# A decayed attention on one core: the 64-column operands made stationary, two to a pass of the array, with the output turned

## The chip, the cores and the metric

The kernel runs on 1 core of one Trainium2 chip. The metric is the device time of one execution in microseconds (us), as the median of several runs. The kernel before takes 961.24 us (3 runs, 960.85 to 963.16).

A core has five engines that run their own instruction streams and wait for each other by semaphores: TensorE (PE in the profile: it loads a stationary operand, then moves another through it, and writes into the banks of PSUM), VectorE (DVE), ScalarE (ACT), GpSimd (POOL) and SyncE (SP, which here only starts loads). Partitions are the 128 lanes of the on-chip memories. Granted clock is the share of TensorE's full clock that it gets.

## The reference

Three stages in a row, all float32. The first is an attention with a decaying state, for 4 batches, 8 heads, 768 tokens and 64 columns per head:

```python
gamma = 1.0 - 2.0 ** (-5.0 - np.arange(H))
for t in range(S):
    state = gamma * state + einsum('bhd,bhe->bhde', k[:, :, t], v[:, :, t])
    y[:, :, t] = scale * einsum('bhd,bhde->bhe', q[:, :, t], state)
```

Its output, 3072 rows of 512, goes through two mixtures of experts. In each a router (rows times a 512 x 8 matrix) picks one of eight experts per row, and the row goes through that expert's two weight matrices (512 x 1024, relu, 1024 x 512) and is scaled by the router's probability. The first router also adds a bias by a row's modality; the second mixture multiplies by a sigmoid gate.

## The kernel before

**Tiles.** The attention is done in 24 tiles of 128 tokens: 6 chunks of the sequence (`C`), and in each the 4 batches (`B`). A tile `t = c * B + b` covers all 8 heads, as 4 pairs of heads: the 64 columns of two heads fill 128 partitions. Within a tile the recurrence is a matrix product; from one chunk to the next a state per batch is carried, 128 x 128 per pair, of which only the two 64 x 64 blocks on the diagonal are not zero.

**The steps of a tile on TensorE.** All operands are plain float32. The order is written out by hand in `tile` (L372), two tiles behind for the router and one for the attention:
- `scores` (L307): keys times queries for each head, the contraction over the 64 partitions of its head; written to two banks.
- `turn_x` (L355), of the tile two before: four 128 x 128 transposes of the finished rows `x_sb`, because the router needs the rows' columns on the partitions.
- `attend` (L320), of the tile before, first part: the output rows. For each pair the decayed queries `qd_sb` are stationary and the state moves through (L332), then for each head the masked scores `at_sb` are stationary and its 64 columns of values move through (L335), added to the same 64 columns of the bank. Tokens are on the partitions of the output.
- `attend`, second part (L344): the state's update, decayed keys `kd_sb` (128 columns, a pair) stationary, the pair's 128 columns of values moving. Not done in the last chunk.
- `route_x` (L364), of the tile two before: the router's four products, `xT` stationary, 8 columns of weights moving (L351).

**The other engines.** VectorE (`weigh`, `move_state`, `add_bias`, L818 to L856) multiplies the keys by their decay, masks the scores, decays the state (L842) and adds the update, of which it reads the two diagonal blocks (L848), then adds the bias to the logits. ScalarE (L533 to L569) copies the output rows from their bank to `x_sb` (L549), starts their store to the memory tensor `x_rows` (L551), and copies the turned tile to `xT` (L540). GpSimd (`decay_q`, L679) multiplies the queries by their decay; it waits for the product two tiles before. SP loads each tile's operands (L257), 1 MB at a time, into one of four buffers as soon as that batch's state update of the chunk before is done (L268).

**What follows.** When the last logits are there, VectorE works out the routing of all 3072 rows, weights are loaded, and rows are gathered from `x_rows` by GpSimd's indirect DMA (L715), which waits for all stores (L756), as ScalarE (L584) and VectorE (L1046) do before they split the first weights. The two mixtures take up the rest of the time and are not touched by the change.

Of the kernel before, what the change touches and what calls it, by code (L numbers as in the profile page):

```python
# [9 lines left out]
ACT = mybir.ActivationFunctionType  # L10
ALU = mybir.AluOpType
AXX = mybir.AxisListType.X

P = 128
B, H, S, D = 4, 8, 768, 64
C = S // P
NT = B * C
PAIRS = H // 2
DM = H * D
E, FF = 8, 1024  # L20
KD, KF = DM // P, FF // P
NB = NT + E - 1
CH = 1024
NCH = KD * FF // CH + KF * DM // CH
CH1 = KD * FF // CH
# [10 lines left out]

DECAY_COLS = {"mask": H * P, "qdec": PAIRS * P, "kdec": H, "sdec": PAIRS}
FIXED_COLS = {"ident": P, "from": P, "ones": P, "lane": P, "block": NBE, "expert": E,
# [16 lines left out]
def program(nc, qkv, decay, fixed, gates, modality, bias, weights, out):  # L55
    ctx = ExitStack()
    with ctx:
# [3 lines left out]
        def sem(name):  # L61
            return ctx.enter_context(nc.semaphore(name))


        x_rows = nc.dram_tensor("x_rows", (NT * P, DM), F32, kind="Internal").ap()
        y_rows = nc.dram_tensor("y_rows", (NT * P, DM), F32, kind="Internal").ap()

# [85 lines left out]
        early = stacked(lo_at, top)  # L153
        decay_sb = early("decay_sb", [P, DECAY_N])
        qkv_sb = early("qkv_sb", [P, B, 4, DM])
        qd_sb = early("qd_sb", [P, 2, PAIRS, P])
        kd_sb = early("kd_sb", [P, 2, DM])
        at_sb = early("at_sb", [P, 2, H, P])
        state = early("state", [P, B, PAIRS, P])
        state_d = early("state_d", [P, PAIRS, P])  # L160
        x_sb = early("x_sb", [P, 2, DM])
        xT = early("xT", [P, DM])

        def dec(name):
            a, b = DECAY_AT[name]
# [6 lines left out]
        ident = fix("ident")  # L172


        ps = ctx.enter_context(nc.psum_tensor("ps", [P, 8, 512], F32))
        A_BANK, Y_BANK, S_BANK, XT_BANK, LG_BANK = 0, 3, 4, 5, 6
        PRE_BANK, TOT_BANK, SLOT_BANK = 0, 1, 2
        H_BANK, HT_BANK, X_BANK, O_BANK, YT_BANK, LG2_BANK = 0, 2, 4, 5, 6, 7
        STILL_BANK = 7
# [5 lines left out]
        gates_in = sem("gates_in")  # L185
# [8 lines left out]
        y_ready = sem("y_ready")  # L194
        upd_ready = sem("upd_ready")
        state_ready = sem("state_ready")
        x_ready = sem("x_ready")
        x_out = [sem(f"x_out{i}") for i in range(2)]
        xT_turned = sem("xT_turned")
        xT_ready = sem("xT_ready")  # L200
        lg_ready = sem("lg_ready")
        lg_added = sem("lg_added")
        dve_step = sem("dve_step")
# [36 lines left out]
        def wait(eng, s, n):  # L240

            if not (isinstance(n, int) and n <= 0):
                eng.wait_ge(s, n)  # L243
# [57 lines left out]
        def _(pe):  # L301
# [5 lines left out]
            def scores(c, b):  # L307
# [3 lines left out]
                wait(pe, at_ready, t)  # L311
                for p in range(PAIRS):
                    for hh in range(2):
# [6 lines left out]
            def attend(c, b):  # L320

                t = c * B + b
                pe.wait_ge(at_ready, t + 1)
                pe.wait_ge(qd_ready, t + 1)
                fresh = isinstance(c, int) and c == 0
                if not fresh:
                    pe.wait_ge(state_ready, t - (B - 1))
                wait(pe, x_ready, t)
                for p in range(PAIRS):
                    cols = slice(p * P, (p + 1) * P)  # L330
                    if not fresh:
                        pe.matmul(ps[:, Y_BANK, cols], qd_sb[:, b % 2, p], state[:, b, p], start=True, stop=False)  # L332
                    for hh in range(2):
                        h = 2 * p + hh
                        mm = pe.matmul(ps[:, Y_BANK, h * D:(h + 1) * D], at_sb[:, b % 2, h],  # L335
                                       qkv_sb[:, b, 2, h * D:(h + 1) * D], start=fresh, stop=(fresh or hh == 1))
                mm.then_inc(y_ready, 1)
                if is_last(c):
                    return
                pe.wait_ge(kd_ready, t + 1)  # L340
                wait(pe, state_ready, t)
                for p in range(PAIRS):
                    cols = slice(p * P, (p + 1) * P)
                    mm = pe.matmul(ps[:, S_BANK, cols], kd_sb[:, b % 2, cols], qkv_sb[:, b, 2, cols],  # L344
                                   start=True, stop=True)
                mm.then_inc(upd_ready, 1)

            def router(bank, turned, cols):

                for k in range(KD):  # L350
                    mm = pe.matmul(ps[:, bank, 0:cols.stop - cols.start], turned[:, k * P:(k + 1) * P],  # L351
                                   gates_sb[:, k, cols], start=(k == 0), stop=(k == KD - 1))
                return mm

            def turn_x(c, b):  # L355
                t = c * B + b
                pe.wait_ge(x_ready, t + 1)
                if isinstance(t, int) and t == 0:
                    pe.wait_ge(ident_in, 16)
                for k in range(KD):  # L360
                    mm = pe.transpose(ps[:, XT_BANK, k * P:(k + 1) * P], x_sb[:, b % 2, k * P:(k + 1) * P], ident)
                mm.then_inc(xT_turned, 1)

            def route_x(c, b):  # L364
                t = c * B + b
                pe.wait_ge(xT_ready, t + 1)
                wait(pe, lg_added, t)
                if isinstance(t, int) and t == 0:
                    pe.wait_ge(gates_in, 16)
                router(LG_BANK, xT, slice(0, E)).then_inc(lg_ready, 1)  # L370

            def tile(c, b):  # L372

                first = isinstance(c, int) and c == 0
                scores(c, b)
                if first:
                    keep_clock(WARM_FIRST[b])
                c1, b1 = (c, b - 1) if b >= 1 else (c - 1, B - 1)
                c2, b2 = (c, b - 2) if b >= 2 else (c - 1, b + B - 2)
                if not (first and b < 2):  # L380
                    turn_x(c2, b2)
                if not (first and b < 1):
                    attend(c1, b1)
                if not (first and b < 2):
                    route_x(c2, b2)

            pe.wait_ge(still_ready, 1)
            keep_clock(WARM_START)
# [4 lines left out]
                    tile(c, b)  # L393
            for b in range(B):
                tile(C - 1, b)
            turn_x(C - 1, B - 2)
            attend(C - 1, B - 1)
            route_x(C - 1, B - 2)
            turn_x(C - 1, B - 1)
            route_x(C - 1, B - 1)  # L400

            def route(m, tiles):

# [130 lines left out]
        def _(act):  # L534
            act.dma_start(fixed_sb[:, 0:P], fixed[:, 0:P]).then_inc(ident_in, 16)

            def turned_x(c, b):
                t = c * B + b
                act.wait_ge(xT_turned, t + 1)
                nc.scalar.activation(xT, ps[:, XT_BANK], ACT.Copy).then_inc(xT_ready, 1)  # L540

            def keep_x(c, b):

                t = c * B + b
                act.wait_ge(y_ready, t + 1)

                half = b // 2
                wait(act, x_out[b % 2], (c * (B // 2) + half) * 16)
                nc.scalar.activation(x_sb[:, b % 2], ps[:, Y_BANK], ACT.Copy).then_inc(x_ready, 1)  # L549
                act.wait_ge(x_ready, t + 1)  # L550
                act.dma_start(x_rows[at(c * P + b * S, P)], x_sb[:, b % 2]).then_inc(x_out[b % 2], 16)  # L551

            def tile(c, b):
                first = isinstance(c, int) and c == 0
                c1, b1 = (c, b - 1) if b >= 1 else (c - 1, B - 1)
                c2, b2 = (c, b - 2) if b >= 2 else (c - 1, b + B - 2)
                if not (first and b < 2):
                    turned_x(c2, b2)
                if not (first and b < 1):
                    keep_x(c1, b1)  # L560

            for b in range(B):
                tile(0, b)
            with act.Fori(1, C) as c:
                for b in range(B):
                    tile(c, b)
            turned_x(C - 1, B - 2)
            keep_x(C - 1, B - 1)
            turned_x(C - 1, B - 1)  # L569

            def exps(m, tiles):
                act.wait_ge(shifted, m + 1)
# [212 lines left out]
        def _(dve):  # L785
# [50 lines left out]
            def move_state(c, b):  # L836
                t = c * B + b
                dve.wait_ge(y_ready, t + 1)
                wait(dve, state_ready, t)
                if isinstance(t, int) and t == 0:  # L840
                    dve.wait_ge(state_zero, 1)
                v.tensor_tensor(state_d, state[:, b], dec("sdec").unsqueeze(2).broadcast_to([P, PAIRS, P]), ALU.mult)\  # L842
                 .then_inc(shifted_state, 1)
                dve.wait_ge(shifted_state, t + 1)
                dve.wait_ge(upd_ready, t + 1)
                for hh in range(2):
                    r = slice(hh * D, (hh + 1) * D)
                    ins = v.tensor_tensor(state[r, b, :, r], state_d[r, :, r],  # L848
                                          ps[r, S_BANK].rearrange("p (a n) -> p a n", n=P)[:, :, r], ALU.add)
                ins.then_inc(state_ready, 1)  # L850

            def add_bias(c, b):
# [264 lines left out]
```

## Time and profile before

| | |
|---|---|
| runs, median (lowest to highest) | 961.24 us (960.85 to 963.16) |
| profiled execution, span | 961.7 us |
| attention, until the last logits | about 152.5 us |
| routing of the first mixture, until its first expert product | about 31 us |
| busy TensorE, VectorE, ScalarE, GpSimd | 907.4, 327.9, 310.7, 451.9 us |

The span is the time between the first and the last instruction of one profiled execution; it lies between the lowest and the highest of the runs, and no other time of that execution is listed.

How to read it: in the rows further down, PE is a matmul and PEld a weight load, which overlap each other. A row of a timeline has a start, a length, the engine, the line of the kernel, the operation, the output and its inputs, the shape, and how many instructions in a row were merged into it; in brackets how long the engine had been idle before, and who ended that. 128*128 is the size of the stationary operand (partitions * columns), 128x64 the moving one.

### The profile page before, as it was taken

The numbers are of one execution on the slowest core, as the hardware profiler recorded it, in microseconds if no ns is written. First come the engines' busy times: TensorE is split into PE (matmuls) and PEld (weight loads), VectorE is DVE, ScalarE is ACT, GpSimd is POOL, SyncE is SP. The second block draws the span as 40 slices with busy tenths as digits, with TensorE's granted clock in tenths as the row PEclk, the third lists the DMA queues.
The fourth block names the chain that finished last, engine by engine and source line by source line (L and its number), as shares of the span: only waits on it lengthen the run. The fifth ranks groups of instructions, "written<-read, shape, count | busy, mean of one in ns | idle before, by whom it ended". The sixth has DMA issues, their size and how long they took to land. (4 is left out here: it accounts for less than half of the span.)

```text
span 961.7 us, 18400 instructions
## 1 busy us (share of the span) xinstructions
PE 907.4 (94%) x5117; PEld 757.2 (79%) x5118; DVE 327.9 (34%) x445; ACT 310.7 (32%) x548; POOL 451.9 (47%) x438
## 2 busy tenths in 40 slices
PE   8999997689999999999999966999999999999993
PEld 5999994568888888888888734888888888888883
DVE  4655536770000015100002577035510367342500
ACT  1211121233443343434343302233333333333331
POOL 5222222353445345534454633455655566565653
PEclk9999998589999999999999977999999999999997
DMA  8666531671011014310111315143531356252300
GB/s 309 228 216 215 206 130 44 235 234 35 33 44 44 24 42 138 107 33 33 44 41 45 118 43 176 47 131 120 151 106 36 95 162 188 75 151 69 99 32 21
DMA packets 29249, 103.35 MB, mean 107 GB/s; under 512 B 5242, under 2 KB 5402, under 8 KB 26672
## 3 DMA queue, kind: packets, MB, share of 16 engines
q1 hardware_dynamic: 16416, 71.51, 22.8%
q0 software_dynamic: 9216, 25.26, 7.8%
q10 hardware_dynamic: 3600, 6.36, 2.0%
q8 instruction: 10, 0.16, 0.1%
q14 instruction: 7, 0.06, 0.0%
HBM read 87.38 MB, written 20.45 MB: 112 GB/s over the span
## 5 line engine op out<-in xcount | busy, mean ns | idle before, releaser
L1039 DVE CAST w_hi<-stage 128x1024 f32 (+1 forms) x84 | 74.3, 884 | 490.3 <-PE ps L447 417.6
L471 PE MATMUL ps<-w_hi,h_hi 128*128 x432 | 176.3, 408 | 5.8 <-POOL h_lo L728 5.5
L471 PE MATMUL ps<-w_lo,h_hi 128*128 x432 | 171.5, 397 | 0.0
L471 PE MATMUL ps<-w_hi,h_lo 128*128 x432 | 171.5, 397 | 0.0
L721 POOL TENSOR_TENSOR x_lo<-x_full,x_hi 128x512 fp32r<-128x512 f32 x58 | 76.6, 1320 | 192.2 <-ACT x_full L594 192.1
L447 PE MATMUL ps<-w_hi,x_hi 128*128 x432 | 143.3, 413 | 1.9 <-ACT x_hi L593 1.7
L1041 DVE TENSOR_TENSOR w_lo<-stage,w_hi 128x1024 f32 (+1 forms) x88 | 138.8, 1580 | 11.1 <-DVE w_hi L1039 1.7
L447 PE MATMUL ps<-w_hi,x_lo 128*128 x432 | 138.7, 402 | 3.4 <-POOL x_lo L721 3.4
L447 PE MATMUL ps<-w_lo,x_hi 128*128 x432 | 138.5, 402 | 0.0
L728 POOL TENSOR_TENSOR h_lo<-h_full,h_hi 128x512 fp32r<-128x512 f32 x108 | 137.7, 1302 | 1.1
L598 ACT ACTIVATE h_sb<-ps 128x1024 f32<-128x1024 f32 x54 | 55.4, 1026 | 214.8 <-PE ps L447 214.8
L622 ACT ACTIVATE y_sb<-ps,gate_of 128x512 f32<-128x512 f32 x54 | 37.2, 688 | 232.5 <-PE ps L471 232.5
L447 PEld LDWEIGHTS ps<-w_hi,x_lo 128*128 128x128 f32 x432 | 82.4, 192 | 25.0 <-POOL x_lo L721 5.5
L471 PEld LDWEIGHTS ps<-w_hi,h_hi 128*128 128x128 f32 x432 | 82.2, 190 | 23.7 <-issue 6.7
L447 PEld LDWEIGHTS ps<-w_lo,x_hi 128*128 128x128 f32 x432 | 83.0, 192 | 19.9
L471 PEld LDWEIGHTS ps<-w_hi,h_lo 128*128 128x128 f32 x432 | 82.0, 190 | 19.2
L471 PEld LDWEIGHTS ps<-w_lo,h_hi 128*128 128x128 f32 x432 | 82.3, 191 | 16.9
L447 PEld LDWEIGHTS ps<-w_hi,x_hi 128*128 128x128 f32 x432 | 79.1, 193 | 18.2 <-issue 3.1
L683 POOL TENSOR_TENSOR qd_sb<-qkv_sb,decay_sb 128x512 f32<-128x512 f32 x24 | 41.2, 1716 | 94.3 <-PE ps L335 81.3
L605 ACT ACTIVATE h_full<-ps 128x512 f32<-128x512 f32 x108 | 65.0, 602 | 10.7 <-PE ps L455 10.7
L606 ACT ACTIVATE h_hi<-ps 128x512 fp32r<-128x512 f32 x108 | 65.7, 609 | 0.0
L739 POOL DMA_INDIRECT out<-y_sb,scatter_idx x28 | 36.0, 1286 | 50.5 <-ACT y_sb L622 39.9
(147 smaller groups left out, 1066.3 us busy)
## 6 DMA issues: line engine op xcount, KB each, us to landing
stage<-weights SPq DMA_DIRECT2D x88, 512.0 KB, 4.1
qkv_sb<-qkv SPq DMA_DIRECT2D x20, 1024.0 KB, 5.1
x_rows<-x_sb ACTq DMA_DIRECT2D x24, 256.0 KB, 2.4
qkv_sb<-qkv SPq DMA_DIRECT2D x4, 768.0 KB, 4.6
decay_sb<-decay SPq DMA_DIRECT2D x1, 774.0 KB, 8.5
xg<-y_rows,gather_idx POOLq DMA_INDIRECT x31, 3.5
xg<-x_rows,gather_idx POOLq DMA_INDIRECT x29, 3.4
out<-y_sb,scatter_idx POOLq DMA_INDIRECT x28, 2.8
```

The source lines that it names most:

```text
L447: mm = pe.matmul(ps[:, H_BANK + n], x[:, k * P:(k + 1) * P], w[:, bass.ds(off + (k * FF + n * 512), 512)], start=(k == 0 and first), stop= ...
L471: mm = pe.matmul(ps[:, O_BANK], h[:, f * P:(f + 1) * P], w[:, bass.ds(off + (KD * FF + f * DM), DM)], start=(f == 0 and first), stop=(f == ...
L598: nc.scalar.activation(h_sb[:], ps[:, H_BANK:H_BANK + 2].rearrange("p a n -> p (a n)"), ACT.Relu)\
L605: nc.scalar.activation(h_full[:, cols], ps[:, HT_BANK + i], ACT.Copy)
L606: nc.scalar.activation(h_hi[:, cols], ps[:, HT_BANK + i], ACT.Copy).then_inc(hhi_ready[m], 1)
L622: nc.scalar.activation(y_sb[:], ps[:, O_BANK], ACT.Copy, scale=gate_of[:, m, at(j)]).then_inc(o_ready[m], 1)
L683: nc.gpsimd.tensor_tensor(qd_sb[:, b % 2].rearrange("p a n -> p (a n)"), qkv_sb[:, b, 0], dec("qdec"), ALU.mult).then_inc(qd_ready, 1)
L721: nc.gpsimd.tensor_tensor(x_lo[:], x_full[:], x_hi[:].bitcast(F32), ALU.subtract)\
L728: nc.gpsimd.tensor_tensor(h_lo[:, cols], h_full[:, cols], h_hi[:, cols].bitcast(F32), ALU.subtract).then_inc(hlo_ready[m], 1)
L739: pool.indirect_dma_start(target, bass.IndirectOffsetOnAxis(ap=scatter_idx[:], axis=0), y_sb[:], None, bounds_check=bound, oob_is_err=Fals ...
L1039: v.tensor_copy(w_hi[:, cols], raw).then_inc(whi_ready, 1)
L1041: v.tensor_tensor(w_lo[:, cols], raw, w_hi[:, cols].bitcast(F32), ALU.subtract).then_inc(w_ready, 1)
```

## The change

- Output: where queries and masked scores were stationary, now the state and the values are, one head's 64 columns at a time, and the decayed queries and masked scores move, 128 columns each. Head 0 of a pair goes to partitions 0 to 63 of the bank, head 1 to partitions 64 to 127 (`HALVES`). The output comes out turned: columns on the partitions, tokens along the bank.
- Update: decayed keys stationary per head (64 columns), the head's 64 columns of values moving, into the two halves of the partitions; only the diagonal blocks are computed, and they lie side by side in the bank.
- The turned output is what the router needs, so it is copied to `xT`, now two buffers, and `route_x` comes before `turn_x`. The four transposes turn `xT` back into rows, which are copied to `x_sb` and stored.

```diff
+HALVES = (slice(0, D), slice(D, 2 * D))
...
-        xT = early("xT", [P, DM])
+        xT = early("xT", [P, 2, DM])
...
-                wait(pe, x_ready, t)
+                wait(pe, xT_kept, t)
                 for p in range(PAIRS):
                     cols = slice(p * P, (p + 1) * P)
                     if not fresh:
-                        pe.matmul(ps[:, Y_BANK, cols], qd_sb[:, b % 2, p], state[:, b, p], start=True, stop=False)
-                    for hh in range(2):
+                        for r in HALVES:
+                            pe.matmul(ps[r, Y_BANK, cols], state[:, b, p, r], qd_sb[:, b % 2, p], start=True, stop=False)
+                    for hh, r in enumerate(HALVES):
                         h = 2 * p + hh
-                        mm = pe.matmul(ps[:, Y_BANK, h * D:(h + 1) * D], at_sb[:, b % 2, h],
-                                       qkv_sb[:, b, 2, h * D:(h + 1) * D], start=fresh, stop=(fresh or hh == 1))
+                        mm = pe.matmul(ps[r, Y_BANK, cols], qkv_sb[:, b, 2, h * D:(h + 1) * D], at_sb[:, b % 2, h],
+                                       start=fresh, stop=True)
                 mm.then_inc(y_ready, 1)
...
                 for p in range(PAIRS):
-                    cols = slice(p * P, (p + 1) * P)
-                    mm = pe.matmul(ps[:, S_BANK, cols], kd_sb[:, b % 2, cols], qkv_sb[:, b, 2, cols],
-                                   start=True, stop=True)
+                    for hh, r in enumerate(HALVES):
+                        of = slice((2 * p + hh) * D, (2 * p + hh + 1) * D)
+                        mm = pe.matmul(ps[r, S_BANK, p * D:(p + 1) * D], kd_sb[:, b % 2, of], qkv_sb[:, b, 2, of],
+                                       start=True, stop=True)
                 mm.then_inc(upd_ready, 1)
...
+            def route_x(c, b):
+                t = c * B + b
+                pe.wait_ge(xT_kept, t + 1)
+                wait(pe, lg_added, t)
...
+                router(LG_BANK, xT[:, b % 2], slice(0, E)).then_inc(lg_ready, 1)
+
             def turn_x(c, b):
                 t = c * B + b
-                pe.wait_ge(x_ready, t + 1)
+                wait(pe, x_kept, t)
...
                 for k in range(KD):
-                    mm = pe.transpose(ps[:, XT_BANK, k * P:(k + 1) * P], x_sb[:, b % 2, k * P:(k + 1) * P], ident)
-                mm.then_inc(xT_turned, 1)
...
+                    mm = pe.transpose(ps[:, X_ROWS_BANK, k * P:(k + 1) * P], xT[:, b % 2, k * P:(k + 1) * P], ident)
+                mm.then_inc(rows_turned, 1)
...
                 if not (first and b < 2):
+                    route_x(c2, b2)
                     turn_x(c2, b2)
                 if not (first and b < 1):
                     attend(c1, b1)
-                if not (first and b < 2):
-                    route_x(c2, b2)
...
-            turn_x(C - 1, B - 2)
             attend(C - 1, B - 1)
             route_x(C - 1, B - 2)
+            turn_x(C - 1, B - 2)
+            route_x(C - 1, B - 1)
             turn_x(C - 1, B - 1)
-            route_x(C - 1, B - 1)
...
+            def keep_turned(c, b):
 
                 t = c * B + b
                 act.wait_ge(y_ready, t + 1)
+                wait(act, rows_turned, t - 1)
+                nc.scalar.activation(xT[:, b % 2], ps[:, Y_BANK], ACT.Copy).then_inc(xT_kept, 1)
+
+            def keep_x(c, b):
+
+                t = c * B + b
+                act.wait_ge(rows_turned, t + 1)
 
                 half = b // 2
                 wait(act, x_out[b % 2], (c * (B // 2) + half) * 16)
-                nc.scalar.activation(x_sb[:, b % 2], ps[:, Y_BANK], ACT.Copy).then_inc(x_ready, 1)
-                act.wait_ge(x_ready, t + 1)
+                nc.scalar.activation(x_sb[:, b % 2], ps[:, X_ROWS_BANK], ACT.Copy).then_inc(x_kept, 1)
+                act.wait_ge(x_kept, t + 1)
                 act.dma_start(x_rows[at(c * P + b * S, P)], x_sb[:, b % 2]).then_inc(x_out[b % 2], 16)
...
-                    turned_x(c2, b2)
+                    keep_x(c2, b2)
                 if not (first and b < 1):
-                    keep_x(c1, b1)
+                    keep_turned(c1, b1)
...
-            turned_x(C - 1, B - 2)
+            keep_turned(C - 1, B - 1)
+            keep_x(C - 1, B - 2)
             keep_x(C - 1, B - 1)
-            turned_x(C - 1, B - 1)
...
-                for hh in range(2):
-                    r = slice(hh * D, (hh + 1) * D)
+                for r in HALVES:
                     ins = v.tensor_tensor(state[r, b, :, r], state_d[r, :, r],
-                                          ps[r, S_BANK].rearrange("p (a n) -> p a n", n=P)[:, :, r], ALU.add)
+                                          ps[r, S_BANK, 0:PAIRS * D].rearrange("p (a n) -> p a n", n=D), ALU.add)
```

## Rows read from the trace of the kernel before

**Rows 1.** The page, busy time of TensorE and its granted clock in 40 slices.

```profile
PE 907.4 (94%) x5117; PEld 757.2 (79%) x5118; DVE 327.9 (34%) x445; ACT 310.7 (32%) x548; POOL 451.9 (47%) x438
...
PE   8999997689999999999999966999999999999993
...
PEclk9999998589999999999999977999999999999997
```

**Rows 2.** Busy time by stretch: start:end, length, each engine, clock, DMA, GB/s.

```profile
27.76:130.51 102.75, 102.75 (x1021) 100.35 (x1020) 60.70 (x119) 20.31 (x34) 30.14 (x18) 1.00 0.59 210
```

**Rows 3.** Waits from 27.76 to 148 us: total, times, longest.

```profile
POOL qd_sb L683 <- PE ps L335: 76.0, 18, 4.3
ACT xT L540 <- PE ps L361: 54.1, 21, 2.8
ACT x_sb L549 <- PE ps L335: 41.9, 20, 2.1
...
DVE state L848 <- PE ps L344: 5.1, 17, 0.3
```

**Rows 4.** Timeline of the weight loads of one tile.

```profile
80.27 0.97 PEld L344 LDWEIGHTS ps<-qkv_sb,kd_sb 128*128 128x128 f32 x8
81.16 0.97 PEld L351 LDWEIGHTS ps<-gates_sb,xT 128*128 128x128 f32 x8
82.16 0.97 PEld L315 LDWEIGHTS ps<-qkv_sb 64*128 64x128 f32 x16
83.25 0.42 PEld L361 LDWEIGHTS ps<-fixed_sb,x_sb 128*128 128x128 f32 x4
83.64 0.30 PEld L332 LDWEIGHTS ps<-state,qd_sb 128*128 128x128 f32 x2
83.86 0.53 PEld L335 LDWEIGHTS ps<-qkv_sb,at_sb 128*128 128x128 f32 x4
...
86.31 0.41 PEld L344 LDWEIGHTS ps<-qkv_sb,kd_sb 128*128 128x128 f32 x3
```

**Rows 5.** Durations in ns, min/median/max, of matmuls by line, in that tile.

```profile
L351 PE MATMUL ps<-gates_sb,xT x8: 175/256/256, 81.3 to 82.0; 128*128 128x8 f32 x8
...
L335 PE MATMUL ps<-qkv_sb,at_sb x19: 222/275/275, 80.0 to 86.3; 128*128 128x64 f32 x19
...
L344 PE MATMUL ps<-qkv_sb,kd_sb x9: 275/275/328, 80.3 to 86.4; 128*128 128x128 f32 x9
```

**Rows 6.** The other engines in that tile: timeline, and its row of stretches.

```profile
80.61 0.60 ACT L549 ACTIVATE x_sb<-ps 128x512 f32<-128x512 f32 x1 [2.12 <-PE ps L335]
...
83.37 1.29 DVE L831 TENSOR_TENSOR at_sb<-ps,decay_sb 128x512 f32<-128x512 f32 x2
...
83.94 0.60 ACT L540 ACTIVATE xT<-ps 128x512 f32<-128x512 f32 x1 [2.73 <-PE ps L361]
...
80.27:86.31 6.04, 6.04 (x62) 5.90 (x61) 3.62 (x7) 1.20 (x2) 1.79 (x1) 1.00 0.63 217
```

**Rows 7.** Timeline of VectorE and TensorE in the first tiles.

```profile
18.21 0.18 DVE L801 TENSOR_SCALAR r_i<-mod_sb 128x24 int32<-128x24 int32 x1
...
20.34 0.06 DVE L814 MEMSET r_nb<- 128x1 f32 x1
...
22.61 1.16 PE L315 MATMUL ps<-qkv_sb 64*128 64x128 f32 x16 [0.23 <-DVE at_sb L831]
```

**Rows 8.** Timeline of the last tile's weight loads, and the first gather.

```profile
149.03 0.97 PEld L351 LDWEIGHTS ps<-gates_sb,xT 128*128 128x128 f32 x8
149.93 0.42 PEld L361 LDWEIGHTS ps<-fixed_sb,x_sb 128*128 128x128 f32 x4
151.28 0.97 PEld L351 LDWEIGHTS ps<-gates_sb,xT 128*128 128x128 f32 x8 [0.93 <-ACT xT L540]
...
176.15 2.15 POOL L715 DMA_INDIRECT xg<-x_rows,gather_idx  x1 [0.89 <-POOL gather_idx L712]
```

More of the change, by code:

```diff
@@ L175, in program @@
         ps = ctx.enter_context(nc.psum_tensor("ps", [P, 8, 512], F32))
-        A_BANK, Y_BANK, S_BANK, XT_BANK, LG_BANK = 0, 3, 4, 5, 6
+        A_BANK, Y_BANK, S_BANK, X_ROWS_BANK, LG_BANK = 0, 3, 4, 5, 6
         PRE_BANK, TOT_BANK, SLOT_BANK = 0, 1, 2
@@ L196, in program @@
         state_ready = sem("state_ready")
-        x_ready = sem("x_ready")
+        xT_kept = sem("xT_kept")
+        rows_turned = sem("rows_turned")
+        x_kept = sem("x_kept")
         x_out = [sem(f"x_out{i}") for i in range(2)]
-        xT_turned = sem("xT_turned")
-        xT_ready = sem("xT_ready")
         lg_ready = sem("lg_ready")
@@ L353, in router @@
                 return mm
+            def route_x(c, b):
+                t = c * B + b
+                pe.wait_ge(xT_kept, t + 1)
+                wait(pe, lg_added, t)
+                if isinstance(t, int) and t == 0:
+                    pe.wait_ge(gates_in, 16)
+                router(LG_BANK, xT[:, b % 2], slice(0, E)).then_inc(lg_ready, 1)
             def turn_x(c, b):
                 t = c * B + b
-                pe.wait_ge(x_ready, t + 1)
+                wait(pe, x_kept, t)
                 if isinstance(t, int) and t == 0:
@@ L360, in turn_x @@
                 for k in range(KD):
-                    mm = pe.transpose(ps[:, XT_BANK, k * P:(k + 1) * P], x_sb[:, b % 2, k * P:(k + 1) * P], ident)
-                mm.then_inc(xT_turned, 1)
[L364 to L370, printed above, removed]
+                    mm = pe.transpose(ps[:, X_ROWS_BANK, k * P:(k + 1) * P], xT[:, b % 2, k * P:(k + 1) * P], ident)
+                mm.then_inc(rows_turned, 1)
             def tile(c, b):
@@ L535, in _ @@
             act.dma_start(fixed_sb[:, 0:P], fixed[:, 0:P]).then_inc(ident_in, 16)
-            def turned_x(c, b):
+            def keep_turned(c, b):
                 t = c * B + b
-                act.wait_ge(xT_turned, t + 1)
-                nc.scalar.activation(xT, ps[:, XT_BANK], ACT.Copy).then_inc(xT_ready, 1)
+                act.wait_ge(y_ready, t + 1)
+                wait(act, rows_turned, t - 1)
+                nc.scalar.activation(xT[:, b % 2], ps[:, Y_BANK], ACT.Copy).then_inc(xT_kept, 1)
             def keep_x(c, b):
                 t = c * B + b
-                act.wait_ge(y_ready, t + 1)
+                act.wait_ge(rows_turned, t + 1)
                 half = b // 2
                 wait(act, x_out[b % 2], (c * (B // 2) + half) * 16)
-                nc.scalar.activation(x_sb[:, b % 2], ps[:, Y_BANK], ACT.Copy).then_inc(x_ready, 1)
-                act.wait_ge(x_ready, t + 1)
+                nc.scalar.activation(x_sb[:, b % 2], ps[:, X_ROWS_BANK], ACT.Copy).then_inc(x_kept, 1)
+                act.wait_ge(x_kept, t + 1)
                 act.dma_start(x_rows[at(c * P + b * S, P)], x_sb[:, b % 2]).then_inc(x_out[b % 2], 16)
```

## The prediction, made before the kernel ran

> **What bounds the kernel now.** I read the page first, for which engine is full and where [rows 1]: TensorE is busy for 94% of the span, at nine tenths or more in nearly every slice, and its granted clock is full but for the two routings and the last slice. The busy share alone does not say that the attention stage, the only one that the change touches, hangs on TensorE; that needs a table of that stretch [rows 2]. From 27.76 to 130.51 us TensorE is busy in all of 102.75 us at clock 1.00, while VectorE has 60.70, ScalarE 20.31 and GpSimd 30.14. A tile has 60 passes (each float32 product shows as two passes, each transpose as one): 1021 / 60 is 17 tiles, 6.04 us each. The waits of this stretch [rows 3] are all of other engines for TensorE or for loads; TensorE's name is nowhere on the left. So a nanosecond taken off or put onto TensorE's stream there comes out one for one, as long as no other engine passes it.
>
> Then the stream itself, by the starts of the weight loads in one tile [rows 4]; starts are better than durations here, since a load (192 ns) and a matmul (about 275) overlap their neighbours. State update (L344): 80.27 to 81.16, 0.89 us for 8 passes, 112 ns each. Router (L351): 1.00 us for 8. Scores (L315): 1.09 us for 16. Turning (L361): 0.39 us for 4. The attention product (L332 and L335): 83.64 to 86.31, 2.67 us for 24 passes, 111 each. What the reader is to see: passes that move 8, 64 or 128 columns all stand 112 ns apart. The price of a pass over 128 stationary columns is its weight load, not what is moved; by the shortest records [rows 5], 175, 222 and 275 ns for 8, 64 and 128 columns, moving costs about (275 - 222) / 64 = 0.83 ns a column, so 106 ns for 128 and 53 for 64, hidden under the load. Only the scores are cheaper: their operands lie in two halves of 64 rows, used alternately, and the 16 passes come to 56 ns each (two per 112) plus about 0.14 us.
>
> **The change, part by part.**
>
> *The attention product.* 24 passes of 128 stationary columns become 32 of 64 (16 for the state, 16 for the values), all moving 128 columns, alternating between two halves of the columns. No pass of this form is in the trace. Bounds: two halves at once cannot beat the moving time, 106 / 2 = 53 ns a pass; no overlap and a load as dear as now is 112. The nearest row is the scores', also two alternating halves of the array with 128 moving columns: 56 ns inside [rows 4]. I take 56, since moving width and alternation are the same, though the halves are rows there. 32 x 56 = 1.79, and 0.06 for the half pair at the start and end, 1.85 us: 0.82 less. The whole gain sits in the values, whose 16 passes took 1.79 us and now take half.
>
> *The state update.* 8 passes become 16 of half the stationary and half the moving columns. At 56 ns: 0.90 us, as now (0.89). Lower bound: moving 53 ns in two halves at once, 27 ns a pass, 0.43; upper 112, 1.79. I take 56, by the same row.
>
> *One more turnover of the array.* Now the stream goes from whole to row halves and back once a tile. The router's 1.00 us is 0.10 over 8 x 112, the scores' 1.09 is 0.14 over 17 x 56; I read these as the array emptying. After, it goes rows, whole, columns, rows: one more, 0.12 us. Ends: 0 and 0.25.
>
> The Trainium skill, page "TensorE: Matmul & The Clock Gate", Part 3 "The mechanism", says that a weight load overlaps a matmul in flight only when their row groups differ; both column halves use all rows, so this rule speaks against the change. Taken with its word "only" the present 128-row passes could not stand at 112 ns with a load of 112 and a move of 106 [rows 4, 5]; they would be 218 apart. The row decides, the rule gets a small chance below.
>
> *Copies, turning, storing.* Per tile ScalarE still does two copies of 0.60 us [rows 6], with their roles exchanged: after the product it fills the turned tile (now two buffers), after the turning it fills the rows and issues the store. The router moves ahead of the turning and no longer needs it; its input is ready after the copy, 0.6 us, under the state update and scores (some 2 us on TensorE). The turning needs only the copy of the tile before. The product's wait for its bank ends 0.6 us after the previous product: same cover. ScalarE's queue behind a late turning holds the next copy out of the bank; TensorE does the turning before the product, and between there are 1.85 us for one copy and one DMA issue, about 1 us. All this I cost at nothing; without that cover a copy would show, 0.6 us a tile. Stores start about a tile later; the gather that reads them starts at 176.15 us [rows 8], some 24 us after the last, so nothing waits. SP's and GpSimd's queues keep their order. VectorE's adds keep their shape and read a contiguous bank instead of a strided one: 0, plus or minus 0.1, off the path.
>
> *Does another engine become the bound?* At 6.04 - 0.82 + 0.01 + 0.12 = 5.35 us a tile VectorE needs 3.62 [rows 6], ScalarE 1.20, GpSimd 1.79. The masked scores finish at 84.66 [rows 6], 3.5 us ahead of the next scores (86.31 + 0.89 + 1.00 = 88.20); that loses 0.7. DMA is at 0.63 [rows 6] and would be at 0.71. No.
>
> *Sum.* 0.69 us a tile. From 27.76 us on there are products of tiles 3 to 23, 21 of them: 14.5 us. For the first three VectorE sets part of the pace: its bias preparation, 18.21 to 20.40, sits between two tiles, and TensorE once waits 0.23 us for masked scores [rows 7]. I give these half, 1.0 (ends 0 and 2.1). At the end the last logits now need copy, turning, copy, router in a row: 2.25 us from the last product's end (149.03) to the last router's first load (151.28) [rows 8]. After, the router needs one copy, hidden under the router and turning of the tile before: 0.90 (8 x 112 ns) + 0.44 (4 x 0.11 us) + 0.12 = 1.46, 0.8 less. Everything after hangs on these logits, so all shifts: 14.5 + 1.0 + 0.8 = 16.3 us. The profiled span, 961.7, is 0.5 above the median of the runs, 961.24, and inside their spread, so I take the sum off the median: **945 us**.
>
> **The rivals.**
>
> *The update halves as well* (27 ns a pass). 20 updates x 0.45 = 9 us more: 936. For: half the columns are loaded and moved. Against: loads of two column halves come out of the same 128 rows, and nothing in the trace shows two loads of one row at once.
>
> *Partial overlap.* If passes cost what the scores cost with everything in, 1.09 / 16 = 68 ns, the two parts take 48 x 68 = 3.27 against 3.56: 0.29 a tile, 6 us in 21 tiles, with the start and end 7.3: 954. For: the turnover may fall within each head pair, as the accumulating passes meet in one bank. Against: the present accumulating passes show no gap.
>
> *The halves do not run side by side* (slower). Then moving is no longer hidden: 32 x 107 = 3.42 us for the product, 0.75 more, the update 16 x 56 as now, 0.12 for the turnover: +0.87 a tile. 21 x 0.87 = 18.3, half of three more 1.3, less 0.8 at the end: 980. It decides where a pass costs more than (2.67 + 0.89 - 0.18) / 48 = 70 ns. For: no column half is in this trace. Against: the row halves do run side by side, so the array can hold two products.
>
> *Loads and matmuls take turns.* A pair of halves then costs two loads (2 x 53) and one shared move: 213 ns in the product, 160 in the update; 3.42 + 1.28 + 0.12 against 3.56, +1.26 a tile: 26.5 + 1.9 - 0.8 gives 989. The 112 ns spacing of loads and matmuls that share all rows speaks against it [rows 4, 5]. It is what the rule of the Trainium skill named above, taken literally, would bring.
>
> **How the numbers follow.** About 0.3%, 2.9 us, is what a measurement of this kernel can tell from no change. The forecast has 0.60, the halved update 0.12, partial overlap 0.09, no side by side 0.14, turns 0.05. The range holds the first three, 0.81: from 936 less 2 for the ends of the turnover and the start, to 954 plus 3: 934 to 957. Faster by over 0.3%: 0.60 + 0.12 + 0.06 of the partial case = 0.78; within: 0.03; slower: 0.14 + 0.05 = 0.19.
>
> **What the profile after would show.** Weight loads of the product in pairs, a tile's product in about 1.85 us, the update in 0.9, scores starting every 5.35 us; no wait of TensorE for the copies; last logits 0.8 us sooner after the last product; routing and both mixtures unchanged in length. A product over 2.67 us, or TensorE idle before the router or the product, would make the prediction wrong; so would routing that lengthens by what was gained.

## The result, and the profile after

| | before | after |
|---|---|---|
| median of the runs | 961.46 us (4 runs) | 947.92 us (4 runs, 946.38 to 950.21) |
| ratio | | 0.9846 (95% interval 0.982 to 0.9872) |
| span of the profiled execution | 961.7 us | 944.6 us |
| scores of the fifth tile start | 27.76 us | 26.59 us |
| scores of the last tile start | 140.81 us | 127.65 us |
| last bias add to the logits | 152.37 us | 137.35 us |

The forecast was 945, the range 934 to 957. In every run whose span is listed the time is about 1.8 us longer than the span. So the execution profiled before (span 961.7) took some 2 us more than its median, not 0.5 as the prediction took it, and the one profiled after (time 946.38, span 944.6) is the fastest of its four: the spans differ by 17.1 us, the medians by 13.5. Of the 17.1, 15.0 had been gained when the last logits were ready. The rest lies in the routing and the first mixture, which no kernel here changes and which together took between 399 and 406 us in the ten profiles.

The stretch that answers to [rows 2], again 17 tiles (start:end, length, TensorE, its loads, VectorE, ScalarE, GpSimd, clock, DMA share, GB/s):

```profile
26.59:118.27 91.68, 84.67 (x1297) 77.78 (x1293) 58.78 (x119) 20.27 (x35) 30.22 (x18) 1.00 0.67 237
```

A tile takes 91.68 / 17 = 5.39 us instead of 6.04; the forecast was 5.35. But TensorE is no longer busy all the time: 7.0 us are missing, 0.41 a tile. The timeline of one tile shows where (loads of TensorE, the matmuls of one update, and VectorE), to be read beside [rows 4]:

```profile
79.97 0.63 PE L347 MATMUL ps<-qkv_sb,kd_sb 128*64 128x64 f32 x16
...
80.19 0.69 DVE L846 TENSOR_TENSOR state_d<-state,decay_sb 128x512 f32<-128x512 f32 x1 [1.81 <-PE ps L337]
...
80.53 0.97 PEld L316 LDWEIGHTS ps<-qkv_sb 64*128 64x128 f32 x16
...
80.92 0.85 DVE L851 TENSOR_TENSOR state<-state_d,ps 64x256 f32<-64x256 f32 x2
81.80 0.17 DVE L858 TENSOR_TENSOR lg<-ps,bias_of 128x8 f32 x1
...
82.08 0.97 PEld L354 LDWEIGHTS ps<-gates_sb,xT 128*128 128x128 f32 x8 [0.57 <-issue]
...
83.56 0.20 PEld L334 LDWEIGHTS ps<-qd_sb,state 128*64 128x64 f32 x4 [0.17 <-issue]
...
83.72 0.25 PEld L337 LDWEIGHTS ps<-at_sb,qkv_sb 128*64 128x64 f32 x4
...
85.25 0.60 PEld L347 LDWEIGHTS ps<-qkv_sb,kd_sb 128*64 128x64 f32 x16
...
85.92 0.97 PEld L316 LDWEIGHTS ps<-qkv_sb 64*128 64x128 f32 x16
```

What to see, from start to start: the product takes 83.56 to 85.25, 1.69 us for 32 passes, 53 ns each. The update takes 0.67 us for 16, with the turnover to the scores in it; it was 0.89. Without the turnover it is some 30 ns a pass: the 16 matmuls of an update span 0.63 us and each lasts 0.22, so that their starts are (0.63 - 0.22) / 15 = 0.027 us apart. And the scores take 1.55 us until the router's first load, where 16 passes and the turnover took 1.09. In that gap the last thing to end is VectorE's bias add (81.80 to 81.97). The waits of the stage say the same, and against [rows 3] TensorE now stands on the left:

```profile
PEld ps L354 <- issue: 8.6, 15, 0.7
PE ps L354 <- DVE lg L858: 7.4, 18, 0.5
...
PE ps L334 <- ACT xT L544: 0.8, 1, 0.8
```

The router (`wait(pe, lg_added, t)`) may not write its bank before VectorE has added the bias to the logits of the tile before. That add stands in VectorE's queue behind the decay of the state, which waits for the product, and behind the adding of the update: 0.69, 0.85 and 0.17 us in a row. Before the change the router came last in a tile and never met this wait.

Two more readings. Durations, min/median/max in ns, to set beside [rows 5]:

```profile
L347 PE MATMUL ps<-qkv_sb,kd_sb x32: 219/222/223, 80.0 to 85.8; 128*64 128x64 f32 x32
...
L334 PE MATMUL ps<-qd_sb,state x16: 272/273/323, 83.6 to 85.0; 128*64 128x128 f32 x16
```

A matmul of a half is not shorter than a whole one with the same moved columns: 222 ns with 64 columns, like the shortest of L335 in [rows 5], and 273 with 128, beside 275. The gain is not in its length but in how many are in flight. And the end of the stage, against [rows 8]:

```profile
132.98 0.44 PE L334 MATMUL ps<-qd_sb,state 128*64 128x128 f32 x4 [0.79 <-ACT xT L544]
...
134.88 1.06 PE L354 MATMUL ps<-gates_sb,xT 128*128 128x8 f32 x8
135.79 0.63 PE L372 MATMUL ps<-fixed_sb,xT 128*128 128x128 f32 x4
136.29 1.03 PE L354 MATMUL ps<-gates_sb,xT 128*128 128x8 f32 x8
...
137.35 0.17 DVE L858 TENSOR_TENSOR lg<-ps,bias_of 128x8 f32<-128x8 f32 x1 [1.21 <-PE ps L354]
```

From the end of the last product (by the start of the router's loads behind it) to the last bias add it is 2.47 us, where it was 3.34 (149.03 to 152.37). But the last product itself now stands 0.79 us for the copy of the one before.

### The profile page after: what moved, and what is told of

It is laid out like the page before. It is cut to its first block and busy times, and to the rows that moved or that the text cites. A ratio compares the mean times of both kernels' runs of the same rounds, so it can differ in the third digit from the quotient of the medians.

```text
span 944.6 us, 19072 instructions
## 1 busy us (share of the span) xinstructions
PE 879.7 (93%) x5440; PEld 724.8 (77%) x5446; DVE 324.7 (34%) x445; ACT 310.5 (33%) x548; POOL 452.7 (48%) x438
```

## The experiments

The theory after the result: (a) the halves run side by side, at about 53 ns a pass in the product and 30 in the update; (b) the early router waits for the bias add, 0.47 us a tile; (c) a turnover of the array costs 0.1 to 0.2 us. The rivals stand with each run.

**1. The bias add first in VectorE's queue.**

```diff
+                if not (first and b < 2):
+                    add_bias(c2, b2)
                 if not (first and b < 1) and not is_last(c1):
                     move_state(c1, b1)
-                if not (first and b < 2):
-                    add_bias(c2, b2)
```

> The changed kernel with VectorE adding the bias to the logits before it moves the state instead of after. Theory (the router, moved early, waits for its logits' bank until VectorE has added the bias, which stands behind the state update in its queue): from the scores to the router 1.10 us as in the last chunk instead of 1.55, tile 5.39 -> 4.92 us, some 19 tiles x 0.47 = 9 us, 939 us. Rival (the 0.5 us ahead of the router is the array emptying after the row halves, and no wait): tile stays 5.39, 948 us.

Measured: 938.45 us (ratio to before 0.9755, 0.9715 to 0.9794). The loads of a tile:

```profile
81.81 0.97 PEld L316 LDWEIGHTS ps<-qkv_sb 64*128 64x128 f32 x16
82.91 0.97 PEld L354 LDWEIGHTS ps<-gates_sb,xT 128*128 128x128 f32 x8
...
86.75 0.97 PEld L316 LDWEIGHTS ps<-qkv_sb 64*128 64x128 f32 x16
```

1.10 us from the scores to the router, 4.93 us a tile (86.75 - 81.81 = 4.94). The wait was real, all of it on the path, and cost some 9 us (ratio 0.9755 against 0.9846).

**2. The same passes, one half after the other.**

```diff
-                for p in range(PAIRS):
-                    cols = slice(p * P, (p + 1) * P)
...
+                for hh, r in enumerate(HALVES):
+                    for p in range(PAIRS):
```

> The changed kernel with all passes of column half 0 of a tile issued before those of half 1, in the product and in the state update; the same instructions in another order. Theory (the gain comes from two halves running side by side): a pass then costs its moving time, 107 ns in the product, so 32 x 107 = 3.4 us against 1.69, and about 56 ns in the update, so 0.9 against 0.46; tile 7.5 us, 21 x 1.7 + 20 x 0.44 = 45 us, 993 us. Rival (the shorter loads alone bring the gain, neighbours need not alternate): 948 us.

Measured: 978.92 us (ratio 1.0183, 1.0154 to 1.0212), slower than before the change. The loads:

```profile
80.78 0.19 PEld L334 LDWEIGHTS ps<-qd_sb,state 128*64 128x64 f32 x2 [0.17 <-issue]
...
81.16 0.25 PEld L334 LDWEIGHTS ps<-qd_sb,state 128*64 128x64 f32 x2
81.38 0.25 PEld L336 LDWEIGHTS ps<-at_sb,qkv_sb 128*64 128x64 f32 x2
...
82.03 0.30 PEld L334 LDWEIGHTS ps<-qd_sb,state 128*64 128x64 f32 x4
...
83.74 0.69 PEld L346 LDWEIGHTS ps<-qkv_sb,kd_sb 128*64 128x64 f32 x12
84.50 0.97 PEld L316 LDWEIGHTS ps<-qkv_sb 64*128 64x128 f32 x16
```

Two passes stand 0.22 us apart, 109 ns a pass: within one half a stationary operand of half the columns brings nothing. So (a) holds, and the rival with the shorter loads falls. The time is 14 us under the 993 expected: product and update took 3.72 us (80.78 to 84.50) instead of 4.3, since the first passes of the second half already run beside the last of the first, at 82.03 and again where the update begins.

**3. The update alone, on the kernel before.**

```diff
-                    mm = pe.matmul(ps[:, S_BANK, cols], kd_sb[:, b % 2, cols], qkv_sb[:, b, 2, cols],
...
+                    for hh, r in enumerate(HALVES):
+                        of = slice((2 * p + hh) * D, (2 * p + hh + 1) * D)
+                        mm = pe.matmul(ps[r, S_BANK, p * D:(p + 1) * D], kd_sb[:, b % 2, of], qkv_sb[:, b, 2, of],
...
```

> The kernel before with the state update alone in column halves, product and router as before. Theory (an update pass costs 29 ns, and each turnover of the array 0.15 to 0.2 us): 0.89 us becomes 16 x 0.029 = 0.47 plus two turnovers, 0.77 to 0.87; tile 6.04 -> 5.92 to 6.02, 959 to 961 us. Rival (turnovers cost next to nothing): 0.42 us a tile, 20 tiles, 953 us.

Measured: 958.18 us (ratio 0.9975, 0.9952 to 0.9998). The loads:

```profile
80.31 0.53 PEld L336 LDWEIGHTS ps<-qkv_sb,at_sb 128*128 128x128 f32 x4
80.90 0.55 PEld L346 LDWEIGHTS ps<-qkv_sb,kd_sb 128*64 128x64 f32 x16
81.51 0.97 PEld L353 LDWEIGHTS ps<-gates_sb,xT 128*128 128x128 f32 x8
...
86.81 0.55 PEld L346 LDWEIGHTS ps<-qkv_sb,kd_sb 128*64 128x64 f32 x16
```

The four loads from 80.31 at 112 ns would let the next start at 80.76; it starts at 80.90: 0.14 us for the turnover in. The update and the turnover out take 0.61. A tile is 86.81 - 80.90 = 5.91 us instead of 6.04, close to the theory's 5.92, and far from the 5.62 of turnovers that cost nothing. The update's own gain of 0.42 us is mostly paid for two turnovers when it is changed alone; behind the changed product, which leaves the array in column halves already, it needs none ahead of it.

**4. The router back behind the product.**

```diff
                 if not (first and b < 2):
-                    route_x(c2, b2)
                     turn_x(c2, b2)
                 if not (first and b < 1):
                     attend(c1, b1)
+                if not (first and b < 2):
+                    route_x(c2, b2)
...
                 t = c * B + b
+                pe.wait_ge(xT_kept, t + 1)
                 wait(pe, x_kept, t)
```

> The changed kernel with the router put back behind the product and the update, as before the change; the turning stays ahead of the product. Theory (early, the router waits for VectorE's bias add; late, it does not, but the array turns over once more): -0.47 + 0.15 = -0.32 us a tile, some 19 tiles, 942 us. Rival (no wait is at work): one turnover more, +0.15 x 20 = 3 us, 951 us.

Measured: 942.21 us (ratio 0.9804, 0.9778 to 0.983).

```profile
80.42 0.97 PEld L316 LDWEIGHTS ps<-qkv_sb 64*128 64x128 f32 x16
81.51 0.42 PEld L373 LDWEIGHTS ps<-fixed_sb,xT 128*128 128x128 f32 x4
82.09 0.20 PEld L334 LDWEIGHTS ps<-qd_sb,state 128*64 128x64 f32 x4 [0.17 <-issue]
...
84.46 0.97 PEld L354 LDWEIGHTS ps<-gates_sb,xT 128*128 128x128 f32 x8
85.44 0.97 PEld L316 LDWEIGHTS ps<-qkv_sb 64*128 64x128 f32 x16
```

A tile is 85.44 - 80.42 = 5.02 us: without the wait, and with one turnover more than in experiment 1, whose price is 5.02 - 4.93 = 0.1 us. So moving the router ahead of the product within each tile lost time: 0.37 us a tile (5.39 - 5.02), and in the whole some 4 us by the ratios (0.9804 against 0.9846) or 6 by the medians (947.92 - 942.21).

**5. Two banks for the logits**, VectorE's order as changed.

```diff
-                wait(pe, lg_added, t)
+                wait(pe, lg_added, t - 1)
...
-                router(LG_BANK, xT[:, b % 2], slice(0, E)).then_inc(lg_ready, 1)
+                router(LG_BANKS[b % 2], xT[:, b % 2], slice(0, E)).then_inc(lg_ready, 1)
```

> The changed kernel, VectorE's order untouched, with the router's logits alternating between two banks, so that the router waits for the bias add of two tiles before. Theory (the wait for the bank is what costs 0.47 us a tile, and putting the bias add first cost VectorE 1 us in the first tiles): tile 4.93 us, tile 4 starts at 26.6 us instead of 27.6, 937.5 us. Rival (something else in VectorE's order did it): tile 5.39, 948 us.

**6. Also two banks for the turned product.**

```diff
-                wait(pe, xT_kept, t)
+                wait(pe, xT_kept, t - 1)
...
-                        mm = pe.matmul(ps[r, Y_BANK, cols], qkv_sb[:, b, 2, h * D:(h + 1) * D], at_sb[:, b % 2, h],
+                        mm = pe.matmul(ps[r, Y_BANKS[b % 2], cols], qkv_sb[:, b, 2, h * D:(h + 1) * D], at_sb[:, b % 2, h],
...
```

> The kernel with two logit banks and also two banks for the turned product, so that the last product does not wait for the copy of the one before. Theory: the 0.79 us of waiting ahead of the last product goes, 936.7 us. Rival (what comes after it waits for something else by then): 937.5 us.

Measured: 939.02 us (0.9774, 0.9761 to 0.9788) with two logit banks, 938.14 us (0.9744, 0.9722 to 0.9765) with both. Loads of a tile with two logit banks:

```profile
80.29 0.97 PEld L316 LDWEIGHTS ps<-qkv_sb 64*128 64x128 f32 x16
81.38 0.97 PEld L354 LDWEIGHTS ps<-gates_sb,xT 128*128 128x128 f32 x8
...
85.22 0.97 PEld L316 LDWEIGHTS ps<-qkv_sb 64*128 64x128 f32 x16
```

The tile is 4.93 us, as it is with both, so the wait for the logits' bank is gone a second way. With two logit banks the last bias add starts at 128.41 us, 8.9 us sooner than in the changed kernel (137.35), both at clock 1.00 in the first tiles.

The finer claims, 1 us for VectorE's order in experiment 1 and 0.8 us for the last product, can't be read from these times, whose runs spread over 932.85 to 940.40 and 934.40 to 939.38. The profiles tell more. The 0.79 us ahead of the last product are gone in experiment 6, and from the start of the last tile's scores to the last bias add it takes 8.59 us (121.88 to 130.47) where experiment 5 took 9.60 (118.81 to 128.41): 1.0 us gained, as the theory has it. And the profile of experiment 6 shows what differs in the first tiles, and that it isn't VectorE's order, which is the changed kernel's here. TensorE in its timeline, and the same stretch as a row (granted clock third from the right):

```profile
17.77 1.16 PE L316 MATMUL ps<-qkv_sb 64*128 64x128 f32 x16
...
23.50 1.16 PE L316 MATMUL ps<-qkv_sb 64*128 64x128 f32 x16 [1.60 <-DVE at_sb L835]
...
26.35 1.98 PE L337 MATMUL ps<-at_sb,qkv_sb 128*64 128x128 f32 x16
...
28.12 1.07 PE L347 MATMUL ps<-qkv_sb,kd_sb 128*64 128x64 f32 x16
29.11 1.16 PE L316 MATMUL ps<-qkv_sb 64*128 64x128 f32 x16
```

```profile
22.00:30.00 8.00, 6.50 (x75) 5.96 (x76) 6.10 (x13) 1.27 (x3) 2.73 (x2) 0.79 0.56 206
```

The product of the third tile takes 1.98 us where the other tiles' takes 1.09, at a mean clock of 0.79: TensorE stands 1.60 us for VectorE's masked scores, and soon after (not shown to be for that reason) the granted clock falls to the lower of its two levels for a while. Experiments 1, 4 and 7 also have 0.79 in this stretch, experiment 5 and the changed kernel 1.00. From the third tile's scores to the fifth's it takes 11.37 us in experiment 1, 11.34 in experiment 6 and 9.78 in experiment 5. So the theory's reading of experiment 1's first tiles falls.

**7. The update whole, in the changed kernel.**

```diff
-                    for hh, r in enumerate(HALVES):
-                        of = slice((2 * p + hh) * D, (2 * p + hh + 1) * D)
...
+                    mm = pe.matmul(ps[:, S_BANK, cols], kd_sb[:, b % 2, cols], qkv_sb[:, b, 2, cols],
...
```

> The changed kernel with the state update as before the change: decayed keys of a pair whole, 128 columns moving; product and router as changed. Theory (an update pass of a half costs 29 ns, a turnover 0.15, and the early router waits behind the update): 0.43 + 0.15 = 0.58 us a tile more, 20 tiles, 959.5 us, almost the kernel before. Rival (the prediction's own term, 56 ns a pass, so that only one turnover more is left): +0.12 to 0.2 a tile, 951 us.

Measured: 954.33 us (ratio 0.9938, 0.9916 to 0.996), between the two.

```profile
80.27 0.97 PEld L346 LDWEIGHTS ps<-qkv_sb,kd_sb 128*128 128x128 f32 x8 [0.17 <-issue]
81.35 0.97 PEld L316 LDWEIGHTS ps<-qkv_sb 64*128 64x128 f32 x16
82.70 0.97 PEld L353 LDWEIGHTS ps<-gates_sb,xT 128*128 128x128 f32 x8 [0.37 <-issue]
...
86.07 0.97 PEld L346 LDWEIGHTS ps<-qkv_sb,kd_sb 128*128 128x128 f32 x8 [0.17 <-issue]
```

The tile is 5.80 us, 0.41 more than changed, not 0.58. From the scores to the router it is 1.35 us here and 1.55 in the changed kernel: the longer update hides part of the wait, of which 3.0 us are left in the stage where there were 7.4. In the changed kernel VectorE's chain hangs on the product's end, not on the update's: it decays the state until 80.88, and the update has ended at 80.60 (79.97 + 0.63). So part of what the update gained went straight into the wait.

**8. The gap in the first tiles filled**, on top of experiment 6: 7 matmuls on zeros ahead of the fourth tile's scores.

```diff
             for b in range(B):
+                if b == 3:
+                    keep_clock(7)
                 tile(0, b)
```

> The kernel with two logit banks and two product banks, and 7 matmuls on zeros ahead of the fourth tile's scores, where TensorE otherwise stands 1.6 us for VectorE's masked scores. Theory (the faster stream opens this gap, and after it the granted clock falls to half for some microseconds in most executions, 0.79 on the mean of 22 to 30 us): clock 1.00 there, tile 4 starts 9.8 us after tile 2 instead of 11.3, 936.5 us, spread of the runs smaller. Rival (the clock falls for another reason): 0.79 again, 938 us or a little more.

Measured: 937.67 us (ratio to before 0.9746, 0.9722 to 0.977; 934.59 to 938.49).

```profile
17.72 1.16 PE L316 MATMUL ps<-qkv_sb 64*128 64x128 f32 x16
...
21.78 1.68 PE L306 MATMUL ps<-still 128*128 128x512 bf16 x7
23.45 1.16 PE L316 MATMUL ps<-qkv_sb 64*128 64x128 f32 x16
...
26.02 1.09 PE L337 MATMUL ps<-at_sb,qkv_sb 128*64 128x128 f32 x16
...
27.51 1.16 PE L316 MATMUL ps<-qkv_sb 64*128 64x128 f32 x16
```

```profile
22.00:30.00 8.00, 8.00 (x95) 6.50 (x93) 7.45 (x15) 1.22 (x3) 2.90 (x2) 1.00 0.74 223
```

Clock 1.00, and 9.79 us from the third tile's scores to the fifth's instead of 11.34. That agrees with the theory but does not show it, since experiment 5 had 1.00 without the filler and there is one profile of each; in the times, 937.67 against 938.14, the 1.5 us can't be told apart. Nor do the kernels of experiments 1, 6 and 8 differ clearly (ratios 0.9755, 0.9744 and 0.9746); they lie some 9 to 10 us under the changed one, nearly all of it from the wait for the bank of the logits.

## Why the prediction was right, and where it was not

The time and the direction came out as forecast, 947.9 against 945. The steps did not all, and the time owes part of its closeness to luck. TensorE idle before the router was a sign that the prediction itself named for being wrong, and that sign came:

- **The product.** Forecast 1.85 us, measured 1.69, 53 ns a pass, which is the lower bound that the prediction gave. The choice of the scores' row as the nearest was right, and experiment 2 shows the mechanism: the gain is in the alternation. Partial overlap, at 68 ns a pass, falls, and so do the two slower rivals, no side by side and turns; the row on which turns were held unlikely, loads and matmuls that share all rows at 112 ns, was a sound reason. By the rule of the Trainium skill that was weighed there ("TensorE: Matmul & The Clock Gate", Part 3 "The mechanism"), a weight load of one half could not have overlapped a matmul of the other, since both use all rows. The trace does not agree: loads start 53 ns apart, and each matmul is recorded as lasting 272.
- **The state update.** This term was mis-sized: 56 ns a pass was taken, some 30 measured (update and one turnover 0.61 to 0.67 us, where 0.90 was taken for the update alone). The rival that the update halves as well was the true one. The argument against it, that two loads from the same rows can't go at once, was no row but an assumption; the lower bound, from the moving time, was right.
- **The turnover.** Forecast 0.12 for one more; one turnover measured 0.1 (experiment 4 against 1) and 0.14 to 0.15 (experiment 3). The idle 0.17 ahead of the product may be another such reading, but the trace names no cause for it.
- **The wait that was missed.** The step "copies, turning, storing" costed the moved router by its input alone. It did not go through its second wait, for the logits' bank, and so not through VectorE's queue, in which the add stands behind the state's decay and update. The text on other engines becoming the bound compared VectorE's busy time with the tile and not the length of this chain. The wait is 0.47 us a tile, 18 times in the waits of the stage, and 7 to 9 us in all by the ratios of experiments 5 and 1.
- **These two cancel.** 20 x 0.42 = 8.4 us that the update gained beyond the forecast (0.90 less 16 x 30 ns), and some 8 to 9 lost in the wait: so 5.39 us a tile stands beside a forecast of 5.35. Two wrong terms made a right sum, and that was luck. Two smaller ones cancel as well: the product is 0.16 us a tile shorter than forecast, and scores, router, turning and turnovers, the wait left out, are 0.16 longer (4.93 - 1.69 - 0.48 = 2.76 in experiment 1, 5.35 - 1.85 - 0.90 = 2.60 forecast). Experiment 7 shows that update and wait are tied: the shorter the update, the longer the wait.
- **First tiles and end.** Forecast 1.0 and 0.8; measured 27.76 - 26.59 = 1.2 and 3.34 - 2.47 = 0.9. The 0.79 us ahead of the last product was costed at nothing: its cover, the update and scores between two products, is not there in the last tile, which the text did not consider.

## What to carry to other kernels

Where TensorE's stream is the bound and an operand has 64 columns, make it stationary and let neighbouring passes alternate between the two halves of the array; the same passes sorted by half were 1.8% slower than the kernel before and 3% slower than the alternating order. When an instruction is moved earlier, go through each of its waits, the one that frees its output bank above all, and read the waiting engine's queue up to the instruction that gives the signal. A right total is no proof of its terms: read each from the profile, since here two errors of 8 to 9 us hid each other, and taking the wait out gave 9 to 10 us more.

## What the runs showed of the hardware that was not expected

- Two halves that share all rows load and move at once: some 30 ns a pass with 64 moved columns, 53 with 128, against 112 for a pass over the whole array.
- A turnover of the array between whole, row halves and column halves costs about 0.10 to 0.15 us, small but paid in every tile. That the array empties in it is the prediction's reading and not shown.
- A faster TensorE stream can lose its clock. In the six profiles of kernels with the product in alternating halves and no filler, TensorE stands ahead of the fourth tile's scores. In four of the six (experiments 1, 4, 6 and 7) the clock was 0.79 over 22 to 30 us and the third tile's product took 1.98 us instead of 1.09. The length of that stand does not decide it alone: after 1.59 to 1.60 us the clock fell in experiments 1 and 6 and held in experiment 5 and the changed kernel, after 2.46 us (experiment 4) and after 0.70 (experiment 7) it fell. What decides whether it falls in a given execution stays open.
